# Projection of two token tiles from seven products of quarters, and the last output steps by output tiles

**Profile.** How to read it: one execution, slowest core, us unless ns; L and a number is a source line. 1 busy time by engine, 2 the same in 40 slices (tenths; PEclk the granted TensorE clock), 3 DMA queues, 4 the chain that set the end, 5 groups by cost and what they waited for, 6 DMA issues and landing times.

```text
span 528.2 us, 9088 instructions
## 1 busy us (share of the span) xinstructions
PE 522.9 (99%) x3652; PEld 431.3 (82%) x3652; DVE 261.7 (50%) x387; ACT 172.1 (33%) x299; POOL 92.4 (18%) x89
## 2 busy tenths in 40 slices
PE   8999999999999999999999999999999999999997
PEld 6888888888888888888888888888888888888885
DVE  4677355655543222222334687487777653322332
ACT  5353333343333212222322334442222214232221
POOL 2223131122000000000003992222222200000000
PEclk9999999999999999999999999999999999999999
DMA  8999483441310000000001111011111111105002
GB/s 288 333 369 329 165 276 103 160 158 47 120 60 21 0 1 0 0 1 0 1 0 42 60 41 60 22 38 62 41 42 40 41 40 40 41 14 187 0 1 79
DMA packets 22344, 43.85 MB, mean 83 GB/s; under 512 B 3344, under 2 KB 3352, under 8 KB 22304
## 3 DMA queue, kind: packets, MB, share of 16 engines
q1 hardware_dynamic: 19824, 35.66, 19.8%
q10 hardware_dynamic: 2448, 7.62, 4.3%
q0 software_dynamic: 32, 0.00, 0.0%
HBM read 38.03 MB, written 5.25 MB: 82 GB/s over the span
## 4 chain that ended last, share of the span: by engine, by line
PE 99%; ACT 0%; DVE 0%; issue 0%; DVEq 0%
PE acc L989 14%; PE acc L991 14%; PE acc L990 14%; PE hid L989 13%; PE hid L991 12%; PE hid L990 12%; PE hid L1211 5%; PE hid L1210 5%; PE hid L1209 5%; PE hid L1021 1%; PE hid L1036 1%; PE hid L1049 1%; PE hid L1060 1%; PE hid L1086 1%; PE acc L1060 0%; PE acc L1049 0%
## 5 line engine op out<-in xcount | busy, mean ns | idle before, releaser
L989 PE MATMUL acc<-g_hi,wb 128*128 128x512 f32 x286 | 111.7, 391 | 0.0
L991 PE MATMUL acc<-g_hi,wb 128*128 128x512 f32 x286 | 111.3, 389 | 0.0
L990 PE MATMUL acc<-g_lo,wb 128*128 128x512 f32 x286 | 111.3, 389 | 0.0
L989 PE MATMUL hid<-xy_hi,wa_hi 128*128 128x512 f32 x256 | 100.0, 391 | 0.0
L991 PE MATMUL hid<-xy_hi,wa_lo 128*128 128x512 f32 x256 | 99.6, 389 | 0.0
L990 PE MATMUL hid<-xy_lo,wa_hi 128*128 128x512 f32 x256 | 99.6, 389 | 0.0
L840 DVE TENSOR_TENSOR g<-g,hid 128x512 f32<-128x512 f32 (+1 forms) x48 | 33.0, 687 | 102.4 <-ACT g L634 102.3
L634 ACT ACTIVATE g<-hid 128x512 f32<-128x512 f32 (+1 forms) x48 | 28.7, 598 | 128.4 <-PE hid L991 128.4
L766 DVE TENSOR_TENSOR g_lo<-g,g_hi 128x512 fp32r<-128x512 f32 (+1 forms) x64 | 50.4, 788 | 39.7 <-ACT g_hi L640 32.9
L989 PEld LDWEIGHTS acc<-g_hi,wb 128*128 128x128 f32 x286 | 53.7, 188 | 11.2
L990 PEld LDWEIGHTS acc<-g_lo,wb 128*128 128x128 f32 x286 | 53.7, 188 | 11.2
(11 more groups left out here) (135 smaller groups left out, 639.1 us busy)
## 6 DMA issues: line engine op xcount, KB each, us to landing
stage<-weights SPq DMA_DIRECT2D x88, 256.0 KB, 3.4
w_out_place<-attn ACTq DMA_DIRECT2D x12, 512.0 KB, 4.8
outT<-x_hi_place SPq DMA_DIRECT2D x11, 256.0 KB, 3.2
x_hi_place<-attn SPq DMA_DIRECT2D x4, 512.0 KB, 8.8
w_out_place<-attn SPq DMA_DIRECT2D x4, 512.0 KB, 7.6
w_dram<-x_lo_place SPq DMA_DIRECT2D x8, 256.0 KB, 5.4
stage<-w_dram SPq DMA_DIRECT2D x8, 256.0 KB, 2.9
x_lo_place<-attn SPq DMA_DIRECT2D x2, 512.0 KB, 6.2
```

The source lines that it names most:

```text
L989: nc.tensor.matmul(out, w_hi, a_hi, start=first, stop=False)
L990: nc.tensor.matmul(out, w_hi, a_lo, start=False, stop=False)
L991: return nc.tensor.matmul(out, w_lo, a_hi, start=False, stop=final)
```

**Timings so far.**

- time, median of 3 (range): 529.99 us (529.9 to 530.66)
- the profiled execution, its span: 530.02 us, 528.2 us
- PE matmul busy (share of the span): 522.9 us (99%), 3652 matmuls
- VectorE busy: 261.7 us (50%), 387 instructions
- ScalarE busy: 172.1 us (33%), 299
- GpSimd busy: 92.4 us (18%), 89
- mean granted TensorE clock: 0.999
- chain that ended last: PE 99%

**Reference program.**

```python
h = x @ w_in                      # 1536x512 @ 512x2048
y = np.maximum(0.01 * h, h) @ w_out     # 2048x512
a = y @ w1                        # 512x1024
b = y @ w2
out = ((a * b) @ w3) @ w_moe2_out # 1024x1024, 1024x512
```

**Modification.** For x of tiles 1 and 2, h = x @ w_in is computed from seven products of quarters. The right operand's quarters are (features 0 to 255, 256 to 511) by (tile 1, tile 2), the left one's are (features) by (pairs of tiles of 128 hidden features); eight steps `e` make four hidden tiles of 128 x 512 each: two for tile 1, two for tile 2. Those of tile 1 go straight to `g` and to `y_step(1, ...)`; those of tile 2 are kept raw in free places (`g2`) until their own pass of 16 `y_step`s, for which the first five tiles of w_out are loaded again (`out_again`). The token sums T1 to T4 are made by VectorE: for x, per chunk, from raw copies and from PSUM, as each chunk is done; for y, from raw copies of `acc` (`make_t`), where GpSimd made them from hi and lo parts. y leaves `acc` as a raw copy and is split later. GpSimd makes S1 to S4 for 16 sets of weights (before, 8). In the last three `out_step`s of tile 2 the loop is by output tile `d`, then by step.

TensorE, before and after:

```diff
-                else:
-                    pe.wait_ge(x_split, CREDIT_X + NCHUNK)
-                    hidden(F1, 0, 1)
-            for f in range(F1):
-                if f + 1 < F1:
-                    hidden(F1 + f + 1, f + 1, 1)
-                else:
-                    hidden(2 * F1, 0, 2)
-                y_step(1, f)
-            for f in range(F1 - 1):
-                hidden(2 * F1 + f + 1, f + 1, 2)
-                y_step(2, f)
+            pe.wait_ge(x_split, CREDIT_X + NCHUNK)
+            for e in range(F2):
+                first_products(e, 1, (g_ready, CREDIT_G + F1 + max(2 * e - 1, 0)))
+                if e == 0:
+                    y_step(0, F1 - 1)
+                else:
+                    y_step(1, 2 * e - 2)
+                sixth_product(e, 1)
+                if e > 0:
+                    y_step(1, 2 * e - 1)
+                last_product(e, 1)
+            for f in range(F1 - 2, F1):
+                y_step(1, f)
+            for q in range(F1 - 1):
+                y_step(2, q)
...
+            def add_to_out(d, f):
+                hi, lo = gated_parts(f)
+                cols = slice(d * P, (d + 1) * P)
+                pe.wait_ge(g_hi_done, N1 + 2 * F2 + f + 1)
+                nc.tensor.matmul(acc[:, d, :], wb[:, w34_slot(f), 0, cols], hi, start=False, stop=False)
+                nc.tensor.matmul(acc[:, d, :], wb[:, w34_slot(f), 1, cols], hi, start=False, stop=False)
+                pe.wait_ge(g_split, CREDIT_G + N1 + 2 * F2 + f + 1)
+                return nc.tensor.matmul(acc[:, d, :], wb[:, w34_slot(f), 0, cols], lo, start=False, stop=f + 1 == F2)
+
             for d in range(2):
...
+                for f in range(F2 - LAST_TOGETHER, F2 - 1):
+                    add_to_out(d, f)
+            add_to_out(2, F2 - LAST_TOGETHER)
             for d in range(2):
...
+                add_to_out(d, F2 - 1).then_inc(bank_done, 1)
+            add_to_out(2, F2 - 2)
+            add_to_out(2, F2 - 1).then_inc(bank_done, 1)
+            for f in range(F2 - LAST_TOGETHER, F2):
+                last = add_to_out(KD_TILES - 1, f)
```

VectorE, the new loops of the pair stage and of the third tile's pass:

```diff
+            for e in range(F2):
+                if e > 0:
+                    dve.wait_ge(g2_ready, 2 * e)
+                join_u2(e, s1, u2)
+                if e + 1 < F2:
+                    for _ in range(2):
+                        weight_lo(w)
+                        w += 1
+                dve.wait_ge(scaled, F1 + e + 1)
+                nc.vector.tensor_tensor(g[:, 0, :], g[:, 0, :], bank(X_BANKS[e % 3]), ALU.max).then_inc(g_ready, 1)
+                join_u3(e, s1, u3)
+                dve.wait_ge(z_used, 2 * e + 1)
+                leaky_later(2 * e + 1, u3)
+                if e + 1 < F2:
+                    s_lo(e + 1)
+                join_s1(e, s1)
+
+                dve.wait_ge(g_split, F1 + 2 * e + 2)
+                leaky_of(g[:, 1, :], s1, g_ready)
+                split_hidden(F1 + 2 * e)
+                join_z(e, u2)
+                leaky_later(2 * e, u2)
+                split_hidden(F1 + 2 * e + 1)
...
+            for q, f in enumerate(LAST_ORDER):
+                split_gated(2 * F1 + q, g2(f))
+                if q in MAKE_T:
+                    make_t(MAKE_T[q])
+                for _ in last_order(q):
+                    weight_lo(w)
+                    w += 1
+                for i in SPLIT_Y.get(q, []):
+                    y_lo(i)
+                if q == SPLIT_S:
+                    s_lo(F2)
+                for _ in range(SPLIT_T_OF_Y.get(q, 0)):
+                    t_lo(j, len(T_SPLIT))
+                    j += 1
```

VectorE, per chunk of x in tile 2 (with `MAKE_T = {0: T1, 1: T3, 2: T2, 3: T4}` and `SPLIT_Y = {4: [0, 1], 5: [2, 3], 7: [4, 5]}` for y):

```diff
+                    nc.vector.tensor_tensor(t_of_chunk(T1, c), b12, b11, ALU.subtract).then_inc(t_made, 1)
+                    nc.vector.tensor_tensor(t_of_chunk(T3, c), b22, x_rows_raw, ALU.subtract).then_inc(t_made, 1)
+                    dve.wait_ge(t_made, made + 1)
+                    nc.vector.tensor_tensor(t_of_chunk(T2, c), b22, t_of_chunk(T1, c), ALU.subtract).then_inc(t_made, 1)
+                    lo_part(of_chunk(xy_lo, c)[:, :, 2:4, :], b22, of_chunk(xy_hi, c)[:, :, 2:4, :], x_split)
```

More of the change, by code:

```diff
@@ L77 @@
 X_BANKS, Y_BANK, Z_BANKS = [3, 1, 0], 2, [0, 3, 1]
[L78 to L84, removed]
+GATE_BANKS = [(1, 2), (3, 0)]
+T_SPLIT = [T2, T2, T1, T1, T3, T3, T4, T4]
+SUMS_OF_X = 4 * EARLY_CHUNKS
+SUMS_OF_Y = 4 * 2
+MADE_X = {T1: SUMS_OF_X - 1, T2: SUMS_OF_X, T3: SUMS_OF_X - 2, T4: SUMS_OF_X}
+MADE_Y = {T1: SUMS_OF_X + 6, T2: SUMS_OF_X + 8, T3: SUMS_OF_X + 6, T4: SUMS_OF_X + 8}
+SPLIT_FIRST_SET = 12
+SPLIT_FIRST_SUMS = 13
+SPLIT_T_OF_X = {11: 3, 12: 1, 13: 1, 14: 3}
+AGAIN_OUT = 5
+LAST_ORDER = list(range(AGAIN_OUT, F1)) + list(range(AGAIN_OUT))
+MAKE_T = {0: T1, 1: T3, 2: T2, 3: T4}
+OUT_AGAIN_AT = {2: 0, 3: 1, 4: 2, 5: 3, 6: 4}
+SPLIT_Y = {4: [0, 1], 5: [2, 3], 7: [4, 5]}
+SPLIT_T_OF_Y = {8: 2, 9: 2, 10: 2, 11: 2}
+W34_AT = {12: [0, 1]}
+SPLIT_W12 = 13
+SPLIT_S = 14
+W34_AHEAD = 2
 SPLIT_AGAIN = (1, 3)
+LAST_TOGETHER = 3
 CREDIT_X = 2
@@ L133, in pass_order, with last_order, step_order, set_order @@
     ahead = f + W_IN_AHEAD
-    return names + ([("in", ahead)] if W_IN_EARLY * EARLY_CHUNKS <= ahead < F1 else [])
+    names += [("in", ahead)] if W_IN_EARLY * EARLY_CHUNKS <= ahead < F1 else []
+    return names + (set_order("pair", 0) if f == SPLIT_FIRST_SET else [])
+def last_order(q):
+    names = [("out_again", OUT_AGAIN_AT[q])] if q in OUT_AGAIN_AT else []
+    names += [("w34", f) for f in W34_AT.get(q, [])]
+    return names + (set_order("w12", 0) if q == SPLIT_W12 else [])
+def step_order(f):
+    names = set_order("w12", f + 1) if f + 1 < F2 else set_order("again", 0)
+    return names + ([("w34", f + W34_AHEAD)] if f + W34_AHEAD < F2 else [])
+def set_order(kind, f):
+    return [(kind, 2 * f), (kind, 2 * f + 1)]
 def weight_order():
@@ L144, in weight_order @@
         names += pass_order(f)
-    for f in range(F1):
-        names += last_pass_order(f)
+    for e in range(1, F2):
+        names += set_order("pair", e)
+    for q in range(F1):
+        names += last_order(q)
+    for f in range(F2):
+        names += step_order(f)
     for f in range(1, F2):
-        names += set_order("w12", f)
-    for f in range(F2):
         names += set_order("again", f)
     return names
[L155 to L163, removed]
 ORDER = weight_order()
@@ L168, with staged_before, step_of @@
 NW = len(ORDER)
+STAGE_LEFT = 4
+STAGED = [w % STAGE if w < PLACE["pair", 0] else (w - PLACE["pair", 0]) % STAGE_LEFT for w in range(NW)]
+def staged_before(w):
+    return [v for v in range(w) if STAGED[v] == STAGED[w]]
+def step_of(name):
+    kind, i = name
+    return i // 2 + (F2 if kind == "w12" else 0)
 COPY_BEFORE = [("w3", K34 + RING34 - 1), ("out", W_OUT_AHEAD)]
@@ L279, in bank, with set_slot, t_slot, out_slot @@
             return hid[:, i // 2, i % 2, :]
[L281 to L286, removed]
+        def set_slot(e, i):
+            return FIRST_SET + SET * (e % 2) + i
+        def t_slot(t, row):
+            return 2 * (t - T1) + row
+        def out_slot(f, t):
+            return f + AGAIN_OUT if t == NT - 1 and f < AGAIN_OUT else f
+        def g2_slot(f):
+            return (f - AGAIN_OUT - 1) // 2
+        def w34_slot(f):
+            return f if f < AGAIN_OUT else f + AGAIN_OUT
         sync_steps = sem("sync_steps")
@@ L361, in dest @@
                 return wa_hi[:, i], wa_lo[:, i]
-            if kind in ("w12", "again"):
-                return wa_hi[:, set_slot(i // 2, i % 2)], wa_lo[:, set_slot(i // 2, i % 2)]
-            return wb[:, i, 0, :], wb[:, i, 1, :]
+            if kind in ("pair", "w12", "again"):
+                slot = set_slot(step_of(name), i % 2)
+                return wa_hi[:, slot], wa_lo[:, slot]
+            slot = {"wl": i, "out": i, "out_again": out_slot(i, NT - 1), "w34": w34_slot(i)}[kind]
+            return wb[:, slot, 0, :], wb[:, slot, 1, :]
         def staged_tile(w, like):
-            tile = stage[:, w % STAGE, :]
+            tile = stage[:, STAGED[w], :]
             return tile.rearrange("p (k m) -> p k m", k=KD_TILES) if len(like.shape) == 3 else tile
@@ L530, in _, with weight_sums @@
-            for f in range(F2):
-                w = PLACE["w12", 2 * f]
-                tiles = [stage[:, (w + i) % STAGE, :].rearrange("p (a c) -> p a c", a=2) for i in range(2)]
+            def weight_sums(e):
+                w = PLACE["pair", 2 * e] if e < F2 else PLACE["w12", 2 * (e - F2)]
+                tiles = [stage[:, STAGED[w + i], :].rearrange("p (a c) -> p a c", a=2) for i in range(2)]
                 a11, a12, a21, a22 = [tile[:, i, :] for tile in tiles for i in range(2)]
-                sums = [w_in_lo_place[:, set_slot(f, 2 + i), :].rearrange("p (a c) -> p a c", a=2) for i in range(2)]
+                sums = [w_in_lo_place[:, set_slot(e, 2 + i), :].rearrange("p (a c) -> p a c", a=2) for i in range(2)]
@@ L718, in _ @@
             for f in range(F2):
                 if f == 0:
-                    act.wait_ge(t_made, 2 * T_STEPS)
```

(69 more changed lines are left out.)

563 lines of the change are left out of this document (321 added, 242 removed).

**After the run.** New time over old: 0.9784, so faster.

| | before | after |
|---|---|---|
| time, median (range) | 529.99 us (529.9 to 530.66) | 518.62 us (517.97 to 519.13) |
| the profiled execution, its span | 530.02, 528.2 us | 517.97, 516.2 us |
| PE matmul busy | 522.9 us, 3652 matmuls | 511.6 us, 3604 |
| VectorE busy | 261.7 us (50%), 387 | 323.8 us (63%), 494 |
| ScalarE, GpSimd busy | 172.1, 92.4 us | 193.4, 93.6 us |

The ratio of after to before is 0.9784, 95% interval [0.9772, 0.9796]: 11.4 us less, where 9.8 us was forecast. That is by less than the scatter of either kernel.

The account below looks back on a forecast made before the run. TensorE was taken to bound the kernel throughout: 530.0 - 10.8 = 519.2 us, plus 0.5 to 1 us of waits and a few tenths between stages, less 0 to 0.3 us at the end; predicted 520.2 us, range 518.6 to 524.0.

Parts of the forecast that it names:

- the prediction's main term: x @ w_in of two token tiles: 48 fewer matmuls, all on the path, 48 x 0.225 = 10.8 us less.
- the term for waits: Third tile's output pass: about 0.5 to 1 us of waits, and another few tenths where the stages meet.
- GpSimd's long sums: Output pass: GpSimd's ten long sums per row go away, giving VectorE back some of its added time.
- 9.7 us of VectorE work per step of 14.8 us: New pair stage: some 14 VectorE operations at 0.69 us, up to double beside GpSimd, should fit beside 66 matmuls.
- A second term: After the last matmul: new order of the last three steps frees the other banks earlier, worth 0 to 0.3 us.
- The copy of the last bank: Tail after the last matmul: one bank's copy of 0.58 us, then its store, left unchanged by the new order.
- The way named for the other side: Pair stage and output pass: VectorE misses 24 steps by 0.5 us or more, 12 us, ending at 531 us; slower: 0.02.

**Why the time ended just below the forecast.**

The main cause of the outcome is the matmul count. x @ w_in of two token tiles takes 48 matmuls of 128x512 less, and from the first x @ w_in matmul to the last of the kernel the time fell from 463.19 to 452.30 us, 10.89 us, or 0.227 us for each. With the 48 put back as a repeated product the stretch was 463.22 us again. This was the prediction's main term, 48 x 0.225 = 10.8 us, and it was right: the price was not the 389 ns of a matmul's row but the length of a stretch in which TensorE never idles over the number of matmuls in it.

The step that failed is the term for waits. The prediction added 0.5 to 1 us of TensorE waits in the third tile's output pass (the steps in which TensorE adds the third tile's hidden features to y while VectorE splits them) and a few tenths where the stages meet; there were none. It counted each VectorE operation at its row's 0.69 us, and four such operations, 2.76 us, against a step of 2.72 us seemed to leave nothing. The rows start 0.61 us apart when nothing holds them, as these of the changed kernel's timeline show (the densest steps, start and duration; two operations in a row are joined):

```profile
290.88 0.69 DVE L926 TENSOR_TENSOR g_lo<-w_out_place,g_hi 128x512 fp32r<-128x512 f32 x1 [0.22 <-ACT g_hi L800]
291.49 1.28 DVE L1056 TENSOR_TENSOR w_in_lo_place<-x_lo_place,w_in_lo_place 128x512 f32<-128x512 f32 x2
292.69 0.69 DVE L926 TENSOR_TENSOR wb<-stage,wb 128x512 fp32r<-128x512 f32 x1
293.60 0.69 DVE L926 TENSOR_TENSOR g_lo<-w_out_place,g_hi 128x512 fp32r<-128x512 f32 x1 [0.22 <-ACT g_hi L800]
```

Four operations are 4 x 0.61 = 2.44 us, and VectorE then still stands 0.22 us until ScalarE has rounded the next `g_hi`. On top of that the two-deep buffers give a lead, which the prediction did not count: the step's `g_lo` is ready at 294.2 us (0.61 us behind its start), its matmuls begin 1.2 us later. Either of the two would have been enough, worked out from these figures: 2.44 + 0.22 us stay under 2.72 us, and even at 0.69 us an operation the four densest steps run over by 4 x (4 x 0.69 + 0.22 - 2.72) = 1.0 us, less than the lead. No run parts the two. With one more operation in each of 13 steps the kernel lost 1.45 us from the first x @ w_in matmul to the last, with two more 4.9 us, so the pass was near the edge, but on the free side.

That nothing was lost there has one more reason, which the prediction gave only in passing: GpSimd's long sums are gone from that pass. With the eight sums of y given back to GpSimd, reading the same raw copies, VectorE's splits beside them took up to 1.77 us and not 0.68 us, and TensorE lost 1.2 us. The Trainium skill (SBUF — State Buffer, Terms) describes the port pair of the two engines as held for a full instruction while the other is blocked. The trace agrees: the two engines take turns, VectorE's splits starting every 1.70 us beside four sums of GpSimd in 6.84 us.

In the x stage (h of tiles 1 and 2 from seven products) the prediction said that 9.7 us of VectorE work per step of 14.8 us would fit. Measured were 10.8 us of 15 us in most steps, 12.57 us of 15 where the stage starts, no waits. Two more operations in each step cost 0.9 us, in the second step and just behind the stage; four more cost 5.3 us. The room is real, but it is two operations wide, not the 4.2 us that the idle time suggests: half of that idle time is one wait of 2.06 us for a product, and operations that wait for each other start 0.73 us apart.

A second term was too small: the end. The prediction gave the new order of the last three output steps 0 to 0.3 us; it is worth 0.5 us. From the start of the last matmul to the end of the span it is 3.93 us before, 3.39 us after, 3.90 us with the old order alone put back and 3.42 us with the new order alone in the kernel before. The copy of the last bank is unchanged at 0.58 us, as forecast; its store landed in 2.04 us and not 2.58 us, since the three other stores were issued earlier and were all but done (with the old order put back it took 2.55 us again). This the prediction did not have: it saw the other banks come free earlier, and not that the last store gets shorter by it.

The sum, then: 530.0 - 10.9 - 0.5 = 518.6 us, which is the measured median. That it meets to 0.1 us is partly luck, since the interval of the ratio allows 10.8 to 12.1 us in all, and the changed kernel taken again had a median of 518.43 us beside 530.43 us for the kernel before, 12.0 us apart. The forecast of 520.2 us stood above the sum by the waits that did not come (about 1.1 us), the end (about 0.4 us) and the price of a matmul (0.1 us). With both terms as measured the prediction's own sum is 519.2 - 0.5 = 518.7 us, so its lower bound of 518.6 us had room for both to fail at once and for nothing besides.

The way named for the other side, VectorE missing each of 24 steps by half a microsecond or more, did not happen; it takes four more operations in every step of the x stage to get 0.45 us a step, or two more in every step of the output pass to get 0.7 to 0.9 us in its four densest.

What stays open is a part of the profiles' difference (12.0 us between the spans, against 11.4 us between the medians). Two profiles of the kernel before lost 0.7 and 1.4 us where TensorE stood at about 31.6 and 48 us, ahead of the first x @ w_in matmul, and no profile of the changed kernel did. The change removes one semaphore increment ahead of ScalarE's first load, which brings what waits for that load 0.3 to 0.9 us forward; but with it put back the changed kernel took 518.64 us and had no stall in two profiles, and with it moved the kernel before took 529.82 us, within its scatter. Whether the earlier load, or chance in when weights land, makes the difference is not settled. The medians leave room for up to some 0.6 us of it (12.0 us between the medians when the changed kernel was taken again, 11.4 us explained), and don't show that it is worth anything.

**What to carry to other kernels.**

Where TensorE is busy for the whole of a stretch, price a change by the number of matmuls in a stretch, and price the work of the engines beside it by the distance between starts, not by the duration of a row: on VectorE here 0.61 us for an operation of 128x512 whose inputs are there, 0.73 us for one that waits for the one before, at rows of 0.69 us. Before adding waits to a forecast, look for the lead that double buffers give (1.2 us here), and for what a second engine that reads the same memory does to the first. When a kernel ends in stores, let the earlier ones go early: the last one lands 0.5 us sooner if it is alone, while cutting it in halves brings 0.1 us.

**What was not expected of the hardware.**

- VectorE at 82% busy, in steps of 2.72 us with four operations each, held TensorE up nowhere; one more operation in each of 13 steps already cost 1.45 us, most of it where GpSimd makes its sums of weights.
- An operation of 128x512 on VectorE started 0.61 us behind the one before, 0.73 us if it waited for that one's semaphore.
- A split of 128x512 on VectorE took 1.22 us beside GpSimd's sums of weights and 1.77 us beside its token sums, 0.68 us alone.
- A store of 128 KB landed in 1.7 to 1.9 us, one of 256 KB in 2.0 us, and one of 256 KB issued right behind three others in 2.5 to 2.6 us.
- One semaphore increment ahead of an 8x1 load moved the load's issue by 0.07 us (0.83 against 0.76 us) and what waits for it by 0.3 to 0.9 us.
